# Attention on one core: a table set with both logarithm and exponential, loaded ahead of ScalarE's logarithms

### What does this kernel compute?

```python
B, H, S, D = 4, 8, 768, 48                      # batch, heads, sequence, head dimension
mag = np.sqrt(a_re * a_re + a_im * a_im)
scale = np.minimum(mag, 0.999) / (mag + 1e-06)
a_re_n, a_im_n = (a_re * scale, a_im * scale)
for t in range(S):
    ar, ai = (a_re_n[:, :, t, :, None], a_im_n[:, :, t, :, None])
    new_re = ar * S_re - ai * S_im
    new_im = ar * S_im + ai * S_re
    kv = np.einsum('bhd,bhe->bhde', k[:, :, t], v[:, :, t])
    S_re, S_im = (new_re + kv, new_im)
    y[:, :, t] = np.einsum('bhd,bhde->bhe', q[:, :, t], S_re)
```

### What does the change do?

One statement is added at the head of `logs`, in front of its first wait: ScalarE loads the table set `natural_log_exp_and_others`, in the name of which are both functions. It is left out for the second of the two neighbouring calls that prepare the first tile. So it stands in 11 places. No activation, wait, buffer or order of other work is edited.

```diff
             def logs(t, hf):
 
+                if not (isinstance(t, int) and t == 0 and hf == 1):
+                    nc.scalar.preload_act_table_set("natural_log_exp_and_others")
                 wait(act, s["den_ok"], t * 2 + (hf + 1))
                 nc.scalar.activation(part(turn, hf), part(ratio, hf), ACT.Ln).then_inc(s["den_log"], 1)
                 wait(act, s["capped_ok"], t * 2 + (hf + 1))
```

### Where does the old version spend its time?

One profiled execution on the slowest core, in us unless ns is written; L12 is line 12 of the kernel. 1 busy time (PEld: TensorE's weight loads), 2 busy tenths in 40 slices (PEclk: granted clock), 3 DMA queues, 4 the chain that ended last, 5 costly groups with the idle time before them and its releaser, 6 DMA issues. The chain is left out here.

```text
span 1129.5 us, 27384 instructions
## 1 busy us (share of the span) xinstructions
PE 1021.4 (90%) x10480; PEld 876.2 (78%) x10481; DVE 644.2 (57%) x1373; ACT 563.2 (50%) x910; POOL 210.8 (19%) x193
## 2 busy tenths in 40 slices
PE   5878877888788879889999999999899999999997
PEld 3456656665656667769999999999888888888886
DVE  5577887788779878765555656566642222121210
ACT  7568677767776776205544455444532222222221
POOL 2212131213121322123011110000012222222222
PEclk9567787777787779889999999999999999999999
DMA  9314343342434221084331312230000000000000
GB/s 186 73 33 82 75 90 70 67 99 52 89 61 83 54 58 43 24 278 170 135 121 33 133 65 105 82 112 0 1 1 29 1 28 1 28 8 22 19 10 28
DMA packets 172050, 74.86 MB, mean 66 GB/s; under 512 B 152864, under 2 KB 165280, under 8 KB 171936
## 3 DMA queue, kind: packets, MB, share of 16 engines
q1 hardware_dynamic: 165408, 59.15, 20.9%
q0 software_dynamic: 3072, 9.44, 2.5%
q10 hardware_dynamic: 3456, 4.72, 1.1%
HBM read 63.86 MB, written 9.44 MB: 65 GB/s over the span
## 5 line engine op out<-in xcount | busy, mean ns | idle before, releaser
L1201 PE MATMUL B<-xT,W 128*128 x1488 | 173.0, 277 | 2.5 <-issue 2.4
L1201 PEld LDWEIGHTS B<-xT,W 128*128 128x128 f32 x1488 | 170.7, 193 | 3.0 <-issue 3.0
L1123 DVE TENSOR_TENSOR W2l<-W,W2h 128x768 fp32r<-128x768 f32 x124 | 113.3, 955 | 36.8 <-ACT W2h L1023 36.0
L1391 PE MATMUL L<-zT,high 128*128 128x512 f32 x324 | 126.7, 391 | 2.6 <-DVE low L1347 2.6
L1391 PE MATMUL L<-zT_low,high 128*128 128x512 f32 x324 | 126.8, 392 | 0.0
L1391 PE MATMUL L<-zT,low 128*128 128x512 f32 x324 | 126.7, 391 | 0.0
L1023 ACT ACTIVATE W2h<-W 128x768 fp32r x124 | 104.6, 847 | 33.9 <-PE B L1219 31.5
L303 POOL TENSOR_TENSOR qn<-qe,trig 128x384 f32<-128x384 f32 x48 | 62.9, 1310 | 248.7 <-ACT trig L375 244.7
L1299 POOL TENSOR_TENSOR h_low<-h_full,hz 128x512 fp32r<-128x512 f32 x36 | 46.4, 1289 | 314.2 <-ACT hz L1332 314.2
L1364 DVE TENSOR_TENSOR m<-L,m 128x512 f32<-128x512 f32 x36 | 24.9, 691 | 130.2 <-PE L L1391 130.2
L1332 ACT ACTIVATE hz<-h_full 128x512 fp32r<-128x512 f32 x36 | 22.8, 632 | 149.4 <-DVE h_full L1370 149.4
(11 more groups left out here) (179 smaller groups left out, 2058.5 us busy)
## 6 DMA issues: line engine op xcount, KB each, us to landing
W<-in_moe_w SPq DMA_DIRECT2D x16, 1536.0 KB
are<-in_a_re SPq DMA_DIRECT2D x12, 384.0 KB, 3.9
aim<-in_a_im SPq DMA_DIRECT2D x12, 384.0 KB, 5.1
qin<-in_q SPq DMA_DIRECT2D x24, 192.0 KB, 3.0
kin<-in_k SPq DMA_DIRECT2D x24, 192.0 KB, 3.4
vin<-in_v SPq DMA_DIRECT2D x24, 192.0 KB, 3.2
vblk<-in_v SPq DMA_DIRECT2D x96, 48.0 KB, 2.4
attention_rows<-ysb ACTq DMA_DIRECT2D x24, 192.0 KB, 3.2
```

The source lines that it names most:

```text
L1123: nc.vector.tensor_tensor(W2l[:, g], w2raw[:, bass.ds(base + g * GC, GC)], W2h[:, g], ALU.subtract).then_inc(s["w2_low_ok"], 1)
L1201: ins = nc.tensor.matmul(banks[2 * p + half][:, j % 4 * P:(j % 4 + 1) * P], W1[:, w, c * FF + j * P:c * FF + (j + 1) * P], xf[:, bass.ds(x ...
L1391: ins = nc.tensor.matmul(out_, stationary(a_, c), moving(b_, c), start=(c == 0 and k == 0), stop=(c == count - 1 and k == 2))
```

### How long did it take before?

| what | before |
|---|---|
| executions timed | 1125.24, 1127.86, 1129.23 us |
| span of the profiled execution, first to last instruction | 1129.5 us |
| PE busy | 1021.4 us, 90% |
| DVE busy | 644.2 us, 57% |
| ACT busy | 563.2 us, 50% |
| POOL busy | 210.8 us, 19% |
| mean granted TensorE clock, whole span | 0.903 |
| mean granted TensorE clock, 48 to 500 us | 0.78 |
| PE, DVE, ACT busy of the 452 us from 48 to 500 us | 374.94, 364.60, 306.79 us |

### Faster or slower?

The edit saved 1.6% of the run time.

The changed kernel takes 1108.93 us, median of 4 runs (1107.39 to 1113.63), against 1126.75 us, median of 4 runs before (1125.24 to 1129.23). The ratio is 0.9841, 95% interval 0.9822 to 0.9859: faster by 17.8 us by the medians. That is more than the 14.1 us that the 11 load rows add up to.

A forecast was written before the change was run, and what follows sets the result against it. No engine is full in attention; handovers set step length, with ScalarE awaited at stage 2. Removing 11 loads of 1.283 us, 14.1 us, takes 1127.86 to 1113.8, rounded to 1114.5 us; range 1110.0 to 1121.0.

The forecast's parts named there:

- The explicit load replaces the compiler's, and the one in front of the exponential goes.: ScalarE in stage 2: first load moves to the explicit statement one for one, second disappears; 11 loads of 1.283 us removed.
- The way to 1142 us: Compiler ignores the explicit load and keeps both its own; 11 loads add 14.1 us; slower by over 0.3%: chance 0.06.
- The whole load is on the path in each stage 2.: Stage 2: TensorE stood 1.60 us before the onward product, more than the 1.28 us removed, so the whole step moves up.
- The same in the first tile's preparation, "where nothing else can run".: First tile's preparation: the same order holds, so its load, one of 11 at 1.283 us, counts too.
- 11 times 1.283 = 14.1 us: Whole kernel: gain is 11 removed loads at 1.283 us each, 14.1 us, taking 1127.86 to 1113.8 us.
- Round for a little that other waits take back: Whole kernel: other waits take back a little of the gain, so 1113.8 us is rounded to 1114.5 us.
- half of the steps giving back half of a load: Steps with a removed load: if half gave back half their load, 3.5 us less gain, about 1118 us.

### Why the prediction had the mechanism right and the size wrong

It forecast 1114.5 us with a range of 1110.0 to 1121.0; measured are 1108.93 us, a gain of 17.8 us by the medians instead of 13.4. The direction and the mechanism held. The main cause of the measured time is one table load of 1.283 us that no longer stands, 11 times, between ScalarE's logarithms and the exponentials that TensorE waits for. With that load put back alone the kernel took 1127.27 us against 1127.88 before. With ten loads put back at a place where ScalarE waits anyway it took 1110.04 us. What failed is the size, in two terms of the sum: the price of a load, and the rounding for what the other steps do.

Attention runs in 48 steps, each counted from one copy of transposed rows to the next. Ten of them are the stage 2 steps, in which ScalarE takes the logarithms and the exponential, and one more load stood in the preparation ahead of the steps.

- **The explicit load replaces the compiler's, and the one in front of the exponential goes.** Right: 11 loads at the logarithms as before, none at the exponential, 11 instructions fewer on ScalarE. The way to 1142 us, both kept, did not come about. The Trainium skill has the rule on the page "ScalarE: Activation LUTs", section "Table sets: the hidden batching unit": a logarithm and then an exponential need one load in this set. The trace agrees, 11 loads for both instead of 22.
- **The whole load is on the path in each stage 2.** Right in nine of ten. TensorE's wait for the decay exponential before its onward product (the one that the next step's transposes stand behind) fell from 1.60 to 0.15 us in the stage compared, and the median stage 2 step from 9.88 to 8.30 us. Some 0.17 us of these 1.58 us is the transposes of output rows, ahead of the logarithms, which more often ran at full clock (the logarithms begin 2.75 us into the step instead of 2.91 us). In the tenth the onward product stood behind TensorE's own key products, and the step gave 0.77 us.
- **The same in the first tile's preparation, "where nothing else can run".** Not shown. The exponential came 1.41 us earlier there, but ScalarE's wait for a product of TensorE behind it grew from 0.62 to 1.19 us, and to 2.17 us in the kernel with ten loads put back elsewhere. The second step began at 48.46 to 48.84 us in three profiles with the load and at 46.44 to 48.55 us in four without it.
- **11 times 1.283 = 14.1 us: mis-sized.** The sum took the load's row, and what a load costs is the gap that it makes between its neighbours: the exponential started 1.62 us behind the copy ahead of it with the load, 0.21 us without. That is 1.41 us each, 14.1 us for the ten stage 2 steps and 15.5 us with the eleventh, which alone gives 1111.3 to 1112.7 us from the 1126.75 us before. The Trainium skill, on its page "ScalarE: Activation LUTs", section "What ACT_TABLE_LOAD costs", puts a load at about 1283 ns with a drain of about 1380 ns on top, and the overlap of neighbouring activations at about 93 ns. The 1283 ns are this trace's to the digit and the overlap is of its size (0.10 us between copy and exponential); a drain of that length is not there, as the exponential starts 0.01 us behind the load's end.
- **"Round for a little that other waits take back": wrong, and of the wrong sign.** This 0.7 us, where 2 to 4 us came on top, is the step that put the time outside the range; the price of the load alone would have left it inside. In the traces the steps that the change doesn't touch, those with the squares and with the square root, didn't take anything back but became shorter as well: 156 to 157 us for 18 of them in three profiles with the load and 151.3 to 153.5 us in six without, some 4 us. In the pair compared, TensorE's onward product and transposes took 1.44, 1.06 and 1.06 us before and 0.91, 0.60 and 0.60 us after: the same work at the half and at the full clock. Each of these sums is from one execution, and two of the three with the load were 3 to 4 us slower than the medians of their kernels, so how much of the surplus stands in these steps isn't settled. By the medians the gain was 17.8 us, and 18.3 and 19.3 us between the kernel with the load put back and the changed kernel (1127.27 against 1108.93 and, for a second build of the same program, 1107.96).
- **The range, and half of the steps giving back half of a load.** It allowed for less gain than the sum by more than for more. Only one of the ten stage 2 steps gave back a good part of its load. A delay of about 9 us put in ahead of everything came out as 8 to 10 us at the end, so the surplus isn't a matter of when the attention begins either.

Left open: why the steps that the change doesn't touch gain, and by which way the shorter stage 2 would shift the drop of the clock. With TensorE kept busy in the wait that the load made, and the load in place, the median gained 0.25% (interval 0.06 to 0.44%), but five of twelve executions took 1119.75 to 1121.97 us and the other seven 1125.20 to 1129.16. Only one of the seven was profiled, with the 18 steps at 156.0 us. So that wait can be a part of the cause. Less time at half clock doesn't always mean less time: one more product in every step lowered it from 133.9 to 106.6 us of steps 1 to 40, and the kernel took 1109.05 us. The 3.0 us that the experts and the last layer took less in the profiled pair are not put down to the change. Of four profiles with the load three had the longer time there, of ten with it removed in at least half of its places one, too few to tell.

### What carries over to other kernels?

Price an instruction on the path by the distance between the starts of its neighbours, with and without it, and not by its own row; and ask first what stands behind it, since the same load was worth 1.4 us and more in one place and a tenth of a microsecond in another. Where two functions of one stretch share a table set, name that set ahead of the first; where they don't, put the load ahead of a wait: with the set of the sine loaded ahead of ScalarE's wait for the phase, 24 times, the changed kernel went from 1108.93 to 1097.46 us. In a loop whose engines hand over to each other, allow for the clock: steps that the change doesn't touch can move with it, so the range should reach beyond the plain sum on that side. And before a profile is made the account of a difference, look where its execution lies among the timed ones: here a pair of profiles showed 22.2 us and the medians 17.8.

### What did the runs show of the hardware?

A table load costs 1.28 us of its own and the overlap of the activations around it, 1.41 us together, in all ten stages 2 compared. Of two equal loads with nothing between them only one is in the trace.

After the same wait TensorE's clock can be at either level. At the start of the last layer it stood 1.09 and 2.55 or 2.56 us in all 14 traces. Before:

```profile
813.38 1.50 PE L1381 MATMUL L<-cmat,acc 128*128 128x128 f32 x12 [1.09 <-PEq L907]
817.44 0.61 PE L1391 MATMUL L<-zT,high 128*128 128x512 f32 x1 [2.56 <-DVE low L1347]
817.84 0.63 PE L1391 MATMUL L<-zT_low,high 128*128 128x512 f32 x1
```

After:

```profile
792.83 1.50 PE L1383 MATMUL L<-cmat,acc 128*128 128x128 f32 x12 [1.09 <-PEq L909]
796.89 0.47 PE L1393 MATMUL L<-zT,high 128*128 128x512 f32 x1 [2.55 <-DVE low L1349]
797.19 0.39 PE L1393 MATMUL L<-zT_low,high 128*128 128x512 f32 x1
```

In the one the granted clock is 0.5 from 817.61 to 821.03 us, and the products behind the wait take 0.63 us at this 1.2 GHz level; in the other it is 1.0 throughout and they take 0.39 us at 2.4 GHz; that is some 1.6 us of the last layer (256.3 against 254.7 us from its first to its last transposes). With the change and a delay of 11 copies put in ahead of everything the slow products were there, with 22 copies they weren't.
